# Attention weights of one more key block in two rounded parts, with the rounding of the values on GpSimd

## The edit

Unit 3 (the first key block of the last 320 rows) leaves `WHOLE`: ScalarE's copy of it is rounded, VectorE makes its second part (L3, placed between P0 and P1), and TensorE weighs with two matmuls. The first, rounded half of the values is made on GpSimd in `split_v` instead of on ScalarE (`values_hi`, step v0). On TensorE the scores of the fourth row tile, S3, go ahead of k's transposes, P1. The wait of the next load of values follows `v_used`, which is now raised by unit 0 alone.

```diff
-    WHOLE = (0, 3)
+    WHOLE = (0,)
...
-    ORDER = steps("S0 T0 T1 P0 S1 T2 V0 S2 T3 V1 V2 T4 T5 P1 S3 V3 T6 T7 V4 V5 S4 V6 V7")
-    ACT_ORDER = steps("H0 H1 E0 P0 H2 P1 P2 H3 E1 O0 H4 H5 P3 E2 H6 H7 E3 v0 O1 E4")
-    DVE_ORDER = steps("M0 I0 L1 M1 L2 P0 P1 P2 M2 O0 L4 L5 M3 P3 L6 L7 M4 O1")
+    ORDER = steps("S0 T0 T1 P0 S1 T2 V0 S2 T3 V1 V2 T4 T5 S3 P1 V3 T6 T7 V4 V5 S4 V6 V7")
+    ACT_ORDER = steps("H0 H1 E0 P0 H2 P1 P2 H3 E1 O0 H4 H5 P3 E2 H6 H7 E3 O1 E4")
+    DVE_ORDER = steps("M0 I0 L1 M1 L2 P0 L3 P1 P2 M2 O0 L4 L5 M3 P3 L6 L7 M4 O1")
...
             def split_v(it, i, kk):
...
+                pool.wait_ge(v_in[i], it * 48 + (48 * (kk // 2) + 48))
+                if not (isinstance(it, int) and it * 2 + kk < 2):
+                    pool.wait_ge(summed, upto(it, kk, 2, -2))
+                g.tensor_copy(v_pair[i][:, :, 0:D], raw_v[i][:, :, 0:D]).then_inc(v_hi_ready, 1)
                 pool.wait_ge(v_hi_ready, upto(it, kk, 1, 1))
                 g.tensor_tensor(v_pair[i][:, :, D:P], raw_v[i][:, :, 0:D], v_pair[i][:, :, 0:D], ALU.subtract).then_inc(v_lo_ready, 1)
...
-            def values_hi(it, i, kk, first):
-                act.wait_ge(v_in[i], it * 48 + 48)
-                if not first:
-                    act.wait_ge(summed, upto(it, kk, 2, -2))
-                a.activation(v_pair[i][:, :, 0:D], raw_v[i][:, :, 0:D], ACT.Copy).then_inc(v_hi_ready, 1)
...
-                    elif what == "v" and scoring:
-                        values_hi(it, i, kk, first)
```

## The program it belongs to

```python
# q, k, v: (4, 8, 576, 64), float32
q_rot, k_rot = rotate(q), rotate(k)
scores = matmul(q_rot, k_rot^T) / sqrt(64)          # 576 x 576 per head
attn = exp(scores - max(scores, axis=-1))
attn = attn / (sum(attn, axis=-1) + 1e-9)
x = matmul(attn, v)                                  # heads side by side: (4, 576, 512)
x = sigmoid(xr @ w_r) * (relu(xk @ w_k)**2 @ w_v)    # xk, xr: mixes of x with the token before
u = x + (relu(x^T @ w_tok1) @ w_tok2)^T
out = u + relu(u @ w_ch1) @ w_ch2
```

## The kernel as it stood

| | before |
|---|---|
| time, median of 3 | 960.97 us (959.72 to 961.29) |
| time of the profiled execution | 962.21 us |
| its span | 960.4 us |
| TensorE, VectorE, ScalarE, GpSimd busy | 97%, 81%, 57%, 55% of the span |
| 100 to 140 us (attention), of 40 us | TensorE 39.97, VectorE 36.52, ScalarE 38.94, GpSimd 33.01 |
| fp32 weighing matmuls of 320 columns, 100 to 300 us | 40 records, mean 470 ns |
| two-part weighing matmuls of 320 columns, first and second part | 80 records, mean 383 ns; 60 records, mean 308 ns |
| rounding of the values (ScalarE), 100 to 300 us | 20 records, mean 459 ns |

### Its profile

One profiled execution on the slowest core, in us unless ns is written; L12 is line 12 of the kernel. 1 busy time (PEld: TensorE's weight loads), 2 busy tenths in 40 slices (PEclk: granted clock), 3 DMA queues, 4 the chain that ended last, 5 costly groups with the idle time before them and its releaser, 6 DMA issues.

```text
span 960.4 us, 17790 instructions
## 1 busy us (share of the span) xinstructions
PE 927.5 (97%) x6192; PEld 881.8 (92%) x6192; DVE 775.7 (81%) x1266; ACT 550.9 (57%) x1264; POOL 527.2 (55%) x566
## 2 busy tenths in 40 slices
PE   4999999999999989999999999999989999999996
PEld 3998988988989879999999999989889999999996
DVE  5899899998999869799988997544778777777785
ACT  3999999999999965354435444134332223222333
POOL 6788888887888421777777763029771222102230
PEclk9999999999999999999999999999999999999998
DMA  4233323432222100544555443506458684598303
GB/s 111 56 87 87 86 74 86 107 84 69 53 59 62 30 14 23 148 145 146 149 150 147 145 129 123 237 34 263 197 230 358 242 296 166 219 311 302 111 23 132
DMA packets 143706, 131.87 MB, mean 137 GB/s; under 512 B 67184, under 2 KB 123536, under 8 KB 143632
## 3 DMA queue, kind: packets, MB, share of 16 engines
q1 hardware_dynamic: 143344, 130.60, 41.8%
q10 hardware_dynamic: 288, 0.33, 0.1%
HBM read 87.56 MB, written 43.34 MB: 136 GB/s over the span
## 4 chain that ended last, share of the span: by engine, by line
PE 92%; DVE 3%; issue 2%; ACT 2%; DMA 1%; SPq 0%; DVEq 0%; ACTq 0%
PE psum L971 19%; PE psum L973 19%; PE psum L972 19%; PE psum L921 9%; PE psum L939 9%; PE psum L959 7%; PE psum L953 5%; PE psum L910 2%; PE psum L905 1%; PE psum L1058 1%; DMA out_dram<-staged 0%; DVE r L1756 0%; PE psum L1194 0%; PE psum L906 0%; DVE h_op L1768 0%
## 5 line engine op out<-in xcount | busy, mean ns | idle before, releaser
L1533 DVE TENSOR_REDUCE neg_max<-psum 128x1 f32<-128x576 f32 (+1 forms) x160 | 119.8, 749 | 6.4 <-PE psum L921 4.9
L1256 ACT ACTIVATE probs<-psum,neg_max 128x576 f32<-128x576 f32 (+1 forms) x160 | 118.5, 740 | 5.6 <-DVE neg_max L1533 4.0
L939 PE MATMUL psum<-ident,probs 128*128 128x128 f32 x800 | 114.7, 274 | 0.0
L921 PE MATMUL psum<-kT_hi,qT 128*128 128x288 f32 x320 | 102.2, 334 | 2.0 <-DVE kT_lo L1517 1.4
L870 POOL TENSOR_TENSOR xT<-xT,down_copy 128x768 f32<-128x768 f32 x18 | 34.3, 1914 | 124.5 <-DVE xT L1808 124.4
L939 PEld LDWEIGHTS psum<-ident,probs 128*128 128x128 f32 x800 | 96.3, 141 | 6.6 <-DVE pT_lo L1550 5.3
L971 PE MATMUL psum<-h_op,w_slot 128*128 128x384 f32 x252 | 87.2, 346 | 6.8 <-DVE xT L1784 5.6
L921 PE MATMUL psum<-kT_lo,qT 128*128 128x288 f32 x320 | 91.6, 300 | 0.0
L1269 ACT ACTIVATE pT_hi<-psum 128x320 fp32r<-128x320 f32 (+1 forms) x192 | 84.1, 455 | 7.7 <-PE psum L939 5.3
L971 PE MATMUL psum<-u_op,w_slot 128*128 128x384 f32 x252 | 85.3, 338 | 3.0 <-DVE c L1731 1.3
L972 PE MATMUL psum<-h_op,w_slot 128*128 128x384 f32 x252 | 85.5, 339 | 0.0
(11 more groups left out here) (169 smaller groups left out, 2937.4 us busy)
## 6 DMA issues: line engine op xcount, KB each, us to landing
u_op<-u_kept SPq DMA_DIRECT2D x42, 768.0 KB, 6.0
u_kept<-u_op SPq DMA_DIRECT2D x21, 768.0 KB, 3.2
w_slot<-up_w_kept SPq DMA_DIRECT2D x21, 512.0 KB, 6.9
w_slot<-down_w_kept SPq DMA_DIRECT2D x21, 512.0 KB, 4.6
raw_piece<-in_moe_w_ch_dram SPq DMA_DIRECT2D x96, 64.0 KB, 2.4
up_w_kept<-piece_hi SPq DMA_DIRECT2D x12, 448.0 KB, 2.8
up_w_kept<-piece_lo SPq DMA_DIRECT2D x12, 448.0 KB, 3.7
down_w_kept<-piece_hi SPq DMA_DIRECT2D x12, 448.0 KB, 2.8
```

The costliest lines, as they stand in the source:

```text
L921: ins = t.matmul(bank[:, x, 0:HALF], qT[i][:, tile * P:(tile + 1) * P], keys[:, x * HALF:(x + 1) * HALF], start=(n == 0), stop=(n == 1))
L939: ins = t.transpose(bank[:, at:at + P], probs[i][:, tile, at_key:at_key + P], ident[:, :])
L1256: a.activation(probs[i][0:m, tile, :].rearrange("p (x n) -> p x n", x=2), score_banks[(NT * kk + tile) % 2][0:m, :, 0:HALF], ACT.Exp, bias ...
L1533: d_.tensor_reduce(neg_max[0:m, at:at + 1], score_banks[at][0:m, :, 0:HALF], AX.XY, ALU.max, negate=True).then_inc(maxed, 1)
```

## Forecast, written ahead of the run

The prediction took a cycle through VectorE, TensorE and ScalarE to bound the attention slot. L3's 0.37 to 0.44 us over 31 slots gave 960.97 + 12 = about 973 us; forecast 972.5 us, range 962.0 to 976.0.

## Timing with the edit

Change in run time: +1.8%.

The changed kernel took 979.95 us (median of 4, 979.31 to 980.30) against 961.13 us for the kernel before in the same session: a ratio of 1.0184, 95% interval 1.0169 to 1.0199, so 18.8 us slower. The forecast had the direction, but not the size: 972.5 us, with 976.0 us as its upper end.

The account below looks back on a forecast made before the run.

Parts of the forecast that it names:

- TensorE was not the limit: Attention slot: TensorE looks full but its ends are modelled; taking some 0.25 us a slot off it lies outside the cycle.
- the slot is VectorE's steps from L1 to L7: Attention slot of 10.0 us: 7.2 us of VectorE steps with gaps of some 0.03 us, then 2.80 us through three engines.
- E4: Kernel step, not a run: follows ScalarE's O1 in the attention cycle, within the 2.80 us before VectorE starts L1.
- rounding the values off ScalarE saves nothing: ScalarE ahead of O1: removing 0.46 us of value rounding saves at most 0.07 us, since O1 waited for V7 anyway.
- VectorE's idle time ahead of L1 can't absorb L3: VectorE ahead of L1: the 0.32 us idle gives no room, since H1, which ends it, comes later when L7 does.
- L3 costs 0.37 to 0.44 us a slot: VectorE between L1 and L7: the added subtraction lengthens each slot so, 11.5 to 13.6 us over 31 slots.
- S3 ahead of P1 only keeps TensorE busy: TensorE's order: the swap only fills TensorE while VectorE reaches the k steps later; no cost was put on it.
- GpSimd has room for the copy: GpSimd: it can take over the rounding of the values; no cost was put on it.

## Looking back

### Why the prediction was right in direction and wrong in size

The main cause, as the runs show it: the subtraction L3 that unit 3 now needs on VectorE lies in a cycle through VectorE, TensorE and ScalarE that already set the length of every attention slot. With the two-part unit and L3 alone the kernel took 980.19 us, like the whole change (979.95); with all of the change but L3 it took 965.98; with S3 put back behind k's transposes P1 too, 962.12 against 962.27 for the kernel before. A slot grew by 0.60 us, from 10.12 to 10.72. With L3 one step later on VectorE, behind P1, where it no longer waits for ScalarE's copy of the same unit (H3), the slot was 10.50 us and the time 973.24: 0.22 us of the growth went with the wait, and 0.38 us stayed.

- **That TensorE was not the limit: right.** The trace before shows TensorE busy for 199.8 of 200 us. With two matmuls for one fp32 matmul and without L3 and the swap of S3 and P1, the time still did not move (ratio 1.0000, 0.9990 to 1.0010). The Trainium skill says in "Perfetto Trace Analysis", section Identifying the Most-Contended Engine, that matmul busy share is not a good measure of how close one is to roofline. The trace agrees: a busy share of 99.9% did not make TensorE the limit.
- **That the slot is VectorE's steps from L1 to L7, back to back, plus 2.80 us from L7's end through V7, O1, E4, H0 and H1 to L1: right in the main.** The 2.80 us stayed as they were with L3 in the row. The slot was 10.12 us and not 10.0, and the row was not back to back everywhere: VectorE's O0 started only 0.03 to 0.05 us after ScalarE's O0 had ended.
- **That rounding the values off ScalarE saves nothing: right.** ScalarE was 194.7 of 200 us busy, more than VectorE and GpSimd, and lost 0.46 us of work a slot; in the trace after, it idles 0.69 us in front of O1 instead. The same section of the Trainium skill advises to optimize the engine with the highest occupancy first. Here taking that step off bought nothing, by the ratio of 1.0000 above: the limit is a chain over three engines, and the step stood in front of O1, which waits for V7 in any case.
- **That VectorE's idle time ahead of L1 can't absorb L3: right.** The 0.32 us in front of L1 is still there after the change, for L1 waits for H1, which moves with L7.
- **That L3 costs 0.37 to 0.44 us a slot: wrong, and this is the step that failed.** The forecast put in L3's own time, from its like's length of 485 ns (the 0.44 us from start to start stands in no row it names), and nothing for a wait in front of it. The cost was 0.60 us a slot. In the trace after, L3 puts off what follows by 0.73 us: 0.23 us is VectorE's wait for H3, which stands behind two other copies (P1 and P2) in ScalarE's order, and 0.50 us is L3 itself; every second slot gets 0.26 us back, mostly at O0 and L4. Placed one step later, behind P1, L3 started without a wait, and the kernel took 973.24 us: 979.95 - 973.24 = 6.7 us for the missing term. That this is the forecast's sum of 973 is in part luck. L3 put off the next step by 0.41 us there, as the forecast had it, but in every second slot VectorE made up 0.23 us at O0 and L4 and lost 0.19 us to a new wait in front of L6. The wait for H3 could have been read before. In the trace before, H3 started at 130.69 and ended at 131.13; VectorE started P0 at 130.51, which alone takes 0.43 us in the trace after, so VectorE would have been ready for L3 at 130.94, 0.19 us too early.
- **That S3 ahead of P1 only keeps TensorE busy: wrong, but without effect on the sum.** This swap alone costs 3.7 us (965.97 against 962.27). ScalarE's copy of k then starts 0.04 us after the late transposes end; that this is the way the cost arises is read from the traces. In the full change L3's longer cycle covers it: the full change took 979.95 us, and the kernel with the two parts and L3 but without the swap, its values still rounded on ScalarE, 980.19.
- **That GpSimd has room for the copy: right.** It rounds the values in 453 ns, and the run that keeps this edit and drops L3 and the swap stands at the time before.

Partly open is why slots after the change alternate between 10.60 and 10.84 us. In the shorter ones VectorE's M2, O0 and L4 start 0.67 and 0.33 us after one another, in the longer ones 0.78 and 0.45. In the kernel before both kinds took 10.12 us, with O0 starting as ScalarE's O0 ended. In the shorter ones (even heads) O0 writes partitions 0 to 63, in the longer ones 64 to 127; whether that makes the difference no run shows. The two parts and L3 alone alternate too. With L3 behind P1 the slots are nearly even (10.47 and 10.52), since there the new wait in front of L6 falls into the shorter ones.

### What to carry to other kernels

When several engines with fixed orders of work feed each other, look for the closed chain whose steps leave no gap, not for the busiest engine: here work added to it cost nearly its own time (0.38 us a slot for a step that moved the next one by 0.41), and work removed beside it gave nothing (some 0.7 us a slot taken off two nearly full engines bought 0.0 us). When a step is put into such a chain, check what it waits for on the other engine at that place of the order; one place later saved a third of the loss, 6.7 of 18.8 us. Look too for steps of the chain that start just as another engine's step ends, as O0 did: there added work is partly absorbed. And test the edits of a bundle apart: one that is free inside the bundle can cost by itself, as S3 ahead of P1 did with 3.7 us.

### What was not expected of the hardware

The length of a step is not its cost in a row of steps. L3 runs for 0.49 us, but between P1 and P2 it moved what follows by only 0.41 us (behind P0, apart from the wait, by 0.50: 0.73 less 0.23). Some of VectorE's steps start before the one ahead has ended (P2 at 104.31, while L3 ran from 103.90 for 0.49 us), others only just after its end (P1 at 125.51, behind L3 from 124.98 for 0.49 us). In the slots read here the late ones are those where this step or the one ahead reads or writes partitions 64 to 127 alone, as P0 and P1 do; no run tests whether that decides it.
